# Splitting weight pieces ahead of the downsampled softmax steps on ScalarE and VectorE

### What is the reference?

```python
# attention: q, k, v are (4, 8, 576, 64); each head twice
q_d, k_d, v_d = means over groups of 4 rows          # 144 rows
out_d = softmax(q_d k_d^T / 8) v_d, repeated 4 times
out_local = softmax(q k^T / 8 where |i - j| < 4) v
x = (out_up + out_local), rows of tokens: 2304 x 512
# feed forward
h = x @ w_in;  x = (h * cos(h)) @ w_out              # 512 -> 2048 -> 512
# routed experts, the best of 8 for each token
out[token] = gate * relu(x @ w1[e]) @ w2[e]          # 512 -> 1024 -> 512
```

### What was edited?

On ScalarE the load of the next piece and the split of this one move ahead of the downsampled exponential (`exp_down`). On VectorE the split moves ahead of the downsampled sum (`inverse_down`). Only the ten pieces of attention are concerned.

```diff
@@ ScalarE, the attention loop
                 if 0 <= i < PAIR_ALL:
                     pT_down_copy(i)
-                if 0 <= i + 1 < PAIR_ALL:
-                    exp_down(i + 1)
                 n = i + 1
                 if 0 <= n < PIECES_EARLY:
                     load_piece(n + 1)
                     split_ff(n)
+                if 0 <= i + 1 < PAIR_ALL:
+                    exp_down(i + 1)
@@ VectorE, the attention loop
                 if 0 <= i + 1 < PAIR_ALL:
                     inverse_local(i + 1)
                     shift_down(i + 1)
-                    inverse_down(i + 1)
                 n = i + 1
                 if 0 <= n < PIECES_EARLY:
                     split_ff(n)
+                if 0 <= i + 1 < PAIR_ALL:
+                    inverse_down(i + 1)
```

### What did one profiled run look like?

The page is one execution under the profiler, slowest core; times in us unless marked ns, Lnnn a source line. Parts: engine busy times, 40 slices in busy tenths (PEclk is TensorE's granted clock), DMA queues, the critical chain, the costliest instruction groups (busy, mean ns, idle before and its releaser), DMA issues.

```text
span 940.3 us, 16363 instructions
## 1 busy us (share of the span) xinstructions
PE 844.7 (90%) x5833; PEld 719.0 (76%) x5834; DVE 543.9 (58%) x835; ACT 399.2 (42%) x686; POOL 338.7 (36%) x440
## 2 busy tenths in 40 slices
PE   3797978789999999999999999943999999999996
PEld 2676766679899798799889889732888888888884
DVE  1888786666656656646646655555634525536521
ACT  2676674443424433433433433340543524525521
POOL 4888885334333334324333333401122112211221
PEclk9869697999999999999999999965999999999998
DMA  9889860200000000000000030035615526336111
GB/s 169 195 182 207 190 138 17 88 24 1 34 1 2 34 0 0 26 8 0 0 33 0 0 123 1 0 124 201 213 61 192 168 87 221 107 139 218 39 38 35
DMA packets 89020, 77.96 MB, mean 83 GB/s; under 512 B 64014, under 2 KB 68622, under 8 KB 88976
## 3 DMA queue, kind: packets, MB, share of 16 engines
q1 hardware_dynamic: 81968, 57.97, 22.8%
q0 software_dynamic: 3680, 11.02, 3.4%
q10 hardware_dynamic: 3328, 8.39, 3.0%
HBM read 67.91 MB, written 10.49 MB: 83 GB/s over the span
## 4 chain that ended last, share of the span: by engine, by line
PE 70%; DVE 17%; ACT 6%; issue 3%; DMA 1%; SPq 1%; POOL 1%; DVEq 0%; ACTq 0%; POOLq 0%
PE psum L1193 17%; PE psum L1207 16%; PE psum L1287 13%; PE psum L1304 13%; DVE angle L908 2%; PE psum L1296 2%; PE psum L1222 2%; DVE angle L905 1%; DVE turns L903 1%; ACT angle L722 1%; PE psum L1275 1%; DVE probs L843 1%; ACT angle L724 1%; DVE max_l L840 1%; DVE sum_l L847 1%
## 5 line engine op out<-in xcount | busy, mean ns | idle before, releaser
L1193 PE MATMUL psum<-x_hi,w_in 128*128 128x384 f32 x768 | 218.7, 345 | 9.5 <-DVE turns L911 8.3
L1207 PE MATMUL psum<-w_out,g_hi 128*128 128x512 f32 x576 | 182.3, 398 | 9.2 <-ACT x L734 6.4
L722 ACT ACTIVATE angle<-angle 128x384 f32<-128x384 f32 x96 | 50.4, 525 | 256.9 <-DVE angle L908 256.9
L565 POOL TENSOR_SCALAR g_hi<-turns 128x384 fp32r<-128x384 f32 x96 | 53.5, 558 | 289.1 <-DVE turns L911 286.7
L1193 PEld LDWEIGHTS psum<-x_hi,w_in 128*128 128x128 f32 x768 | 142.3, 190 | 19.0 <-DVE turns L911 13.1
L1193 PE MATMUL psum<-x_lo,w_in 128*128 128x384 f32 x384 | 130.7, 340 | 0.0
L1207 PEld LDWEIGHTS psum<-w_out,g_hi 128*128 128x128 f32 x576 | 106.8, 189 | 30.3 <-ACT x L734 6.1
L911 DVE TENSOR_TENSOR turns<-angle,psum 128x384 f32<-128x384 f32 x96 | 53.3, 555 | 120.3 <-ACT angle L724 120.3
L1287 PE MATMUL psum<-w,xg_hi 128*128 128x512 f32 x352 | 113.8, 405 | 1.4 <-DVE xg_lo L1027 1.4
L1304 PE MATMUL psum<-w,hT_hi 128*128 128x512 f32 x352 | 114.2, 405 | 0.0
L1207 PE MATMUL psum<-w_out,g_lo 128*128 128x512 f32 x288 | 114.0, 396 | 0.0
(11 more groups left out here) (153 smaller groups left out, 1268.2 us busy)
## 6 DMA issues: line engine op xcount, KB each, us to landing
raw_e<-in_moe_w_dram SPq DMA_DIRECT2D x64, 512.0 KB, 5.9
q_nat<-in_q_dram SPq DMA_DIRECT2D x32, 144.0 KB, 4.2
k_nat<-in_k_dram SPq DMA_DIRECT2D x32, 144.0 KB, 3.9
v_grp<-in_v_dram SPq DMA_DIRECT2D x16, 288.0 KB
x_rows<-x SPq DMA_DIRECT2D x18, 256.0 KB, 2.1
v_win<-in_v_dram SPq DMA_DIRECT2D x64, 70.0 KB
raw<-in_moe_w_in_dram ACTq DMA_DIRECT2D x8, 512.0 KB, 5.4
raw<-in_moe_w_out_dram ACTq DMA_DIRECT2D x8, 512.0 KB, 3.5
```

The source lines that it names most:

```text
L565: pool.tensor_scalar(g_hi[r][:, :], turns[r][:, :], 1.0, 1.0, ALU.mult, ALU.mult).then_inc(ghi_done, 1)
L722: act.activation(angle[r][:, :], angle[r][:, :], ACT.Abs).then_inc(act_step, 1)
L1193: ins = pe.matmul(ps_h[r][:, 0:BT], w_in[:, a, k, cut], x[:, k, :], start=k == 0 and a == 0 and x is x_hi, stop=k == KC - 1 and a == 1)
L1207: ins = pe.matmul(ps_acc[t][:, :], g[r][:, cut], w_out[:, f, a, :], start=f == 0 and g is g_hi and a == 0, stop=f == FC - 1 and g is g_lo)
```

### How fast was the old version?

| | us |
|---|---|
| median of 3 runs | 939.99 (939.28 to 940.30) |
| the profiled execution | 942.13 |
| its span, first to last instruction | 940.30 |
| TensorE, busy in the span | 844.7 |
| VectorE | 543.9 |
| ScalarE | 399.2 |
| GpSimd | 338.7 |

### What happened to the run time?

New time over old: 0.9963, so close to no change.

| | before | changed |
|---|---|---|
| median | 940.90 us (22 runs, 939.21 to 942.43) | 937.77 us (22 runs, 933.08 to 940.42) |
| the profiled execution | 942.13 | 936.40 |
| its span | 940.30 | 934.60 |

The ratio is 0.9963, 95% interval 0.9951 to 0.9974: 0.37% faster, some 3.1 to 3.5 us, where 4.7 were forecast. The time lies in the range, above the 937.2 of rival A; 0.9 of the 2.5 us between it and the 935.3 forecast is the kernel before, whose median rose from 939.99 (3 runs) to 940.90. The time alone cannot tell the forecast from rival A; the traces do. The spread of the changed kernel's runs is more than twice that of before.

What follows compares the result with a forecast made beforehand. It took GpSimd to bound the attention turns, where the edit lies. Terms of -4.5 + 0.3 - 0.5 = -4.7 us on the 939.99 us median gave 935.3 us, range 931.5 to 939.0.

Steps and rivals of the forecast that it cites:

- rival A: Attention: half_sum goes before L826, the gap ahead of L540 stays; 0.29 us a turn, 937.2 us; chance 0.22.
- GpSimd sets the turn, with the gap of 0.37 us behind L848.: Attention: GpSimd never rests in its 8.71 us turn except 0.37 us ahead of L540, waiting for what follows L848.
- The stretch is only moved.: Attention, GpSimd: L826 lengthens half_sum by 1.09 us in place of kd; moving the block saves only 0.04 us.
- VectorE gains 0.94 us of lead, L848 falls into v_half, the gap vanishes.: Attention: next L840 starts at 35.2, not 36.14; L848 leaves vd, so L540 follows vd without the 0.37 us gap.
- I let L826 win: Attention: where L826 and half_sum meet, L826 goes first and half_sum is stretched, ending at 34.55.
- the term of 4.5 us: Attention: ten turns with a piece, each 0.45 us shorter from L540 to L540; bounds 0.4 and 6 us.
- The 0.3: Attention: gain lost in two turns that TensorE sets at its 1.2 GHz clock, 0.3 us for both.
- ScalarE's cover: Attention: 1.04 us of ScalarE idle time ahead of L662 absorbs the moved split; cost 0, bounds 0 and 0.4 a turn.
- The turn behind the last piece, 0.5 us: First attention turn without a piece: VectorE's lead passes once into its wait for TensorE's scores; gain 0.5, bounds 0 and 0.94.
- Rival C, the clock: Attention: TensorE's clock is at 1.2 GHz for longer; four more such turns cost 8.7 us, giving 944.0; chance 0.08.
- Rival D, the lead that lasts: Attention: VectorE's lead lasts into five turns without pieces and through slow stretches; 8.2 us gained, 931.8 us; chance 0.10.
- Loads, cost 0: Attention: piece loads move with ScalarE's split, 8.3 us from issue to use against landing times of 3.2 to 6.9; cost 0.

Runs made afterwards that it cites:

- the kernel with the added wait: Changed kernel, but VectorE's split of a piece also waits until GpSimd has finished L540: 939.08 us against 940.32 for the kernel before, ratio 0.9982.
- the third trace: The changed kernel profiled a third time with nothing altered: 933.68 us.
- the three faster versions: Kernel before without L848 and L862 (933.09 us), changed kernel without them (931.68 us), changed kernel writing zeros in place of L826 in attention (935.90 us).

### Why was the prediction right, and where it missed?

- **GpSimd sets the turn, with the gap of 0.37 us behind L848.** Half right. Without L848 and L862 the gap is gone, GpSimd runs without idle time and turns fall by 0.59. But GpSimd does not set the turn alone: with kd back at 0.42, turns fall by only 0.22, because VectorE's chain is nearly as long. The two hold each other up, and moving L826 into VectorE's wait of 0.75 us shortens VectorE's side.
- **The stretch is only moved.** Right: kd fell to 0.42 and half_sum or qd took it over; with zeros written instead, none of the three is stretched.
- **VectorE gains 0.94 us of lead, L848 falls into v_half, the gap vanishes.** Right in the turns with half_sum at 1.70: 8.14 to 8.22 us, better than the 8.26 of the working.
- **"I let L826 win".** This is the step that failed. It wins in five of the ten turns, in each of the three traces. I worked the turn out once, from a start at which VectorE was late, and let it stand for ten. With the lead it gains, VectorE comes to L826 while L540 is still running, and then half_sum goes first and the lead is lost: that is so in ten of the 15 turns that it loses. In the other five ScalarE's split is late (below). The likeliest course and rival A each got half of the turns: (0.48 + 0.25) / 2 = 0.37 a turn in place of 0.45. It is the term of 4.5 us that was too large: the average over the traces is 88.2 us before and 84.4 after for the ten turns, 3.8 less, where 4.5 - 0.3 = 4.2 stood. The 0.3 was not needed: set against turns of 8.14 to 8.45, or of 8.64 and 8.70 before, the slow turns of either kernel cost 1.2 to 1.3 us in ten.
- **ScalarE's cover.** Right in most turns: L662 was 0.03 late in the turn shown, and its wait for L857 was used up. But in five of the 30 turns L673 waits 0.59 to 0.66 us for TensorE's L1133, the split behind it is late, and L826 waits for it:

```profile
72.56 0.65 ACT L673 ACTIVATE probs_dT<-psum 72x576 f32<-72x576 f32 x1 [0.62 <-PE psum L1133]
...
74.18 1.24 DVE L826 TENSOR_TENSOR w_in<-raw,w_in 128x1024 fp32r<-128x1024 f32 x1 [0.47 <-ACT w_in L642]
```

  In all five half_sum goes first, and four of them are among the seven turns over 8.7 us. The sum had this at 0; what it costs by itself is not shown. That the cover matters is shown by VectorE's half alone, 6.4 us slower.
- **The turn behind the last piece, 0.5 us.** Not settled. It took 8.74 and 7.58 before, 7.58, 7.60 and 7.18 after. The 8.74 has a mean granted clock of 0.75 and a wait for TensorE, the others have 1.00, so the kernel before can have the short one too.
- **Rival C, the clock.** It did not turn the sign. In the first traces, the ten turns had a mean clock of 0.79 before (22.89 to 111.37; 0.81 in the shorter stretch of the earlier trace rows) and 0.88 after (22.50 to 106.67), so these traces were not held back. But the traces of the changed kernel are better than its usual run: on average their spans are 5.5 us shorter than those of before, more than the 4.7 forecast, while the medians are 3.1 apart. The three traces average 935.4 and the 22 runs have a median of 937.8; the runs of 939 us and above had a granted clock of 0.946 to 0.952, those below 934 had 0.959 to 0.961. No trace of a run above 939 was taken, so that its lost microseconds lie in attention is likely, not shown. The nearest trace is that of the kernel with the added wait, 940.65 us: its feed-forward stage is as long as the others' (471.1 us from the last L540 to L581), but from the first L540 to the sixteenth it takes 126.9 us, against 121.9 to 123.8 in the changed kernel. Some 1.2 us of that are its five turns more with qd stretched; most of the rest lies in turns of 9.42 and 9.48 at a granted clock of 0.82 and 0.50. This and the smaller turn gain likely separate the 4.7 us forecast from the 3.1 measured.
- **Rival D, the lead that lasts.** It was given 0.10, and it is what the third trace shows, in the five turns without a piece. Together with the clock it likely makes the wide spread.
- **Loads, cost 0.** Right at 8.3 us a turn in two traces; the third waits 0.47 us once. It would have been wrong for the three faster versions.

### What carries over to other kernels?

When two engines take turns on something they share, work out the second and third turn too, not only the first: the lead that an edit gives can be what makes it lose the next meeting. A tiny instruction that must wait for a big one on the other engine (0.17 us of work, a gap of 0.37 us on the bounding engine) can be worth more than moving a large one; look for small rows with several durations. And try the halves of a move across a producer and its consumer together: ScalarE's half alone showed no gain and VectorE's half alone was 0.6% slower, but both together gained.

### What did the runs show of the hardware that I had not expected?

Which of two meeting instructions goes first does not follow the order of their recorded starts. The Trainium skill ("SBUF — State Buffer", section "SBUF: two separate sides") gives the shared port pair to whichever starts first. By the recorded starts the cases are:

| L826 against | it starts | idle time ahead of the GpSimd instruction | first |
|---|---|---|---|
| kd, kernel before | 0.08 us after | about 0.07 us | L826 |
| half_sum, changed kernel (40.32 and 40.36) | 0.04 before, in L540's last 0.08 us | none | L826 |
| half_sum, with the added wait (40.31 and 40.24) | 0.07 after | none | half_sum |
| half_sum, changed kernel (31.68 and 31.91) | 0.23 before, in L540's last 0.27 us | none | half_sum |

The first and the last go against the rule, as far as recorded starts are true starts; that L826 waits while L540 runs agrees with it. What they share is that GpSimd kept its turn where its instructions followed each other without idle time, and lost it where it had waited for itself; the second row fits the rule but not this reading. The mechanism stays open. What the traces show is this: a waiting VectorE instruction gets in where GpSimd pauses, if only for 0.07 us, as L848 does between v_half and vd (46.15 to 46.57 in the changed kernel), and may wait for two instructions where it does not.

Also unexpected was how near the loads were: with the same bytes, DMA's share goes from 0.89 at 8.7 us a turn to 0.99 at 7.6, and TensorE begins to wait for k.
